# Padding ahead of four gate buffers and x2 in a fused RWKV attention and MLP kernel

**Profiler page.** One profiled execution on the slowest core, in us unless ns is written; L12 is line 12 of the kernel. 1 busy time (PEld: TensorE's weight loads), 2 busy tenths in 40 slices (PEclk: granted clock), 3 DMA queues, 4 the chain that ended last, 5 costly groups with the idle time before them and its releaser, 6 DMA issues.

```text
span 343.4 us, 8553 instructions
## 1 busy us (share of the span) xinstructions
PE 332.1 (97%) x3184; PEld 311.3 (91%) x3184; DVE 244.0 (71%) x529; ACT 141.6 (41%) x343; POOL 68.7 (20%) x152
## 2 busy tenths in 40 slices
PE   6888999999999999999999999999999999999996
PEld 6767868999998999999899999899999999998996
DVE  4988788999897777597767598687785612766222
ACT  2215765636474222374312275412374412754110
POOL 5654001242301132000324010332030100100100
PEclk9989999999999999999999999999999999999999
DMA  9956825923143320344521354140000100000101
GB/s 153 221 128 190 279 72 155 258 42 57 23 71 68 52 69 3 45 51 65 113 52 19 44 85 56 38 90 2 2 4 0 42 6 2 0 3 1 48 0 46
DMA packets 89251, 22.79 MB, mean 66 GB/s; under 512 B 83423, under 2 KB 87674, under 8 KB 89210
## 3 DMA queue, kind: packets, MB, share of 16 engines
q1 hardware_dynamic: 87984, 21.84, 31.4%
q10 hardware_dynamic: 1226, 0.41, 0.7%
HBM read 19.87 MB, written 2.36 MB: 65 GB/s over the span
## 4 chain that ended last, share of the span: by engine, by line
PE 90%; DVE 4%; ACT 1%; DMA 1%; issue 1%; POOL 1%; DVEq 0%; ACTq 0%; POOLq 0%
PE hid L621 14%; PE hid L625 12%; PE hid L622 12%; PE acc L633 7%; PE acc L634 7%; PE acc L641 4%; PE acc L640 3%; PE acc L1484 3%; PE pair_a L1405 3%; PE pair_a L633 2%; PE y_ps L1442 2%; PE pair_a L634 2%; PE pair_b L634 2%; PE pair_b L641 2%; PE pair_b L633 2%; PE pair_a L640 2%
## 5 line engine op out<-in xcount | busy, mean ns | idle before, releaser
L1071 ACT ACTIVATE g_hi<-hid 128x256 fp32r<-128x256 f32 x58 | 22.2, 384 | 93.9 <-PE acc L641 80.8
L621 PE MATMUL hid<-xc_hi,w_hi 128*128 128x256 f32 x216 | 54.8, 286 | 1.3 <-DVE xc_lo L1304 0.8
L1324 DVE SCALAR_TENSOR_TENSOR g_lo<-hid,g_hi 128x256 fp32r<-128x256 f32 x58 | 24.4, 420 | 43.0 <-ACT g_hi L1071 43.0
L622 PE MATMUL hid<-xc_hi,w_lo 128*128 128x256 f32 x216 | 52.9, 277 | 0.0
L1092 DVE SCALAR_TENSOR_TENSOR cg<-h_all,cols,cg 128x256 f32<-128x256 f32 x96 | 46.1, 481 | 8.5 <-ACT cg L1034 7.7
L621 PEld LDWEIGHTS hid<-xc_hi,w_hi 128*128 128x128 f32 x216 | 40.6, 188 | 3.9 <-ACT xc_hi L1063 1.5
L622 PEld LDWEIGHTS hid<-xc_hi,w_lo 128*128 128x128 f32 x216 | 40.6, 188 | 0.0
L633 PE MATMUL acc<-w_hi,g_hi 128*128 128x384 f32 x116 | 40.0, 345 | 0.0
L634 PE MATMUL acc<-w_lo,g_hi 128*128 128x384 f32 x116 | 39.1, 337 | 0.0
L621 PE MATMUL hid<-x_hi,win_hi 128*128 128x258 f32 (+1 forms) x144 | 38.5, 296 | 0.4 <-ACT x_hi L983 0.3
L622 PE MATMUL hid<-x_hi,win_lo 128*128 128x258 f32 (+1 forms) x144 | 36.7, 283 | 0.0
(11 more groups left out here) (196 smaller groups left out, 762.1 us busy)
## 6 DMA issues: line engine op xcount, KB each, us to landing
v_in<-in_v SPq DMA_DIRECT2D x12, 192.0 KB, 3.2
lent<-in_moe_w_ch SPq DMA_DIRECT2D x6, 384.0 KB, 5.3
lent<-in_moe_w_in SPq DMA_DIRECT2D x6, 256.0 KB, 4.6
lent<-in_moe_w_out SPq DMA_DIRECT2D x4, 384.0 KB, 6.9
w_two<-in_w SPq DMA_DIRECT2D x6, 192.0 KB, 5.7
k_two<-in_k SPq DMA_DIRECT2D x6, 192.0 KB, 5.2
bv<-in_k SPq DMA_DIRECT2D x6, 192.0 KB, 3.2
ruk<-in_r SPq DMA_DIRECT2D x6, 192.0 KB, 3.0
```

The lines of the kernel that those rows point to most:

```text
L621: pe.matmul(out_ps, wh, xh, start=i == 0, stop=False)
L622: pe.matmul(out_ps, wl, xh, start=False, stop=False)
L1071: act.activation(relu_parts(n, j)[0], hid[j % 2][:, 0:GP], ACT.Relu)\
L1324: dve.scalar_tensor_tensor(out=low, in0=hid[j % 2][:, 0:GP], scalar=0.0, in1=high.bitcast(F32), op0=ALU.max, op1=ALU.subtract).then_inc(s_ ...
```

**Old kernel.**

| what | value |
|---|---|
| time, median of 3 | 343.99 us (343.73 to 344.01) |
| the profiled execution's span | 343.4 us |
| TensorE matmul busy | 332.1 us (97%) |
| TensorE weight load busy | 311.3 us (91%) |
| VectorE busy | 244.0 us (71%) |
| ScalarE busy | 141.6 us (41%) |
| GpSimd busy | 68.7 us (20%) |
| mean granted TensorE clock | 0.995 |

**Reference program.**

```python
state = w_t * state + k_t v_t            # per head, y_t = r_t (state before + u * k_t v_t)
h = relu(x @ w_in)                       # 1536 rows, 384 -> 1024
c = conv over 3 neighbouring rows of h, weights conv_w
x2 = (h * sigmoid(c)) @ w_out            # 1024 -> 384
xn = layernorm(x2) * g_ln
out = x2 + relu(xn @ w_ch1) @ w_ch2      # 384 -> 1536 -> 384
```

**Patch.** A pad of 32 float32 (128 bytes in each partition) is declared ahead of each of `g_hi0`, `g_hi1` and `g_lo0`, and one of 16 (64 bytes) ahead of `g_lo1` and `x2`. The gate buffers then stand 128, 256, 384 and 448 bytes past a multiple of 512, where they stood at 0; the weight rows that move past them (`wout_hi`, `wout_lo`, `w2_hi`, `w2_lo`) stay at multiples of 512. The pads add up to 512 bytes ahead of `x2` and what follows it. No instruction, wait or semaphore is changed.

```diff
--- before.py
+++ after.py
@@ -124,10 +124,16 @@
         g_sb = [cg[:, (HBUFS + i) * GP:(HBUFS + i + 1) * GP] for i in range(2)]
 
         rows = g_sb[0][0:TAPS * JF + KD, 0:P]
-        g_hi = [sb(f"g_hi{i}", [P, GP], F32R) for i in range(2)]
-        g_lo = [sb(f"g_lo{i}", [P, GP], F32R) for i in range(2)]
-
-        x2 = sb("x2", [P, G, DM])
+        PADS = {"g_hi0": 32, "g_hi1": 32, "g_lo0": 32, "g_lo1": 16, "x2": 16}
+
+        def spaced(name, shape, dt=F32):
+            sb(f"pad_{name}", [P, PADS[name]])
+            return sb(name, shape, dt)
+
+        g_hi = [spaced(f"g_hi{i}", [P, GP], F32R) for i in range(2)]
+        g_lo = [spaced(f"g_lo{i}", [P, GP], F32R) for i in range(2)]
+
+        x2 = spaced("x2", [P, G, DM])
 
         xc = cg[:, 0:G * DM].rearrange("p (b n) -> p b n", b=G)
         stats = sb("stats", [P, G, 6])
```

**Effect.** Change in run time: +0.44%.

| | before | changed |
|---|---|---|
| median of 9 executions | 343.99 us | 345.41 us |
| lowest | 343.73 us | 345.24 us |
| ratio, 95% interval | | 1.0044 (1.0028 to 1.0059) |
| span of the profiled execution | 343.4 us | 343.5 us |

The account below looks back on a forecast made before the run. The prediction took TensorE, 90% of the chain that ended last, as the bound. Its one term, 588 x (0 to -1 ns), gave 0 to -0.6 us, taken as nearly nothing: 343.9 us, range 342.5 to 344.7 us.

Parts of the forecast that it names:

- the forecast of no change: Whole kernel: 343.9 us predicted, with chance 0.72 for a time within 0.2%.
- The new places bring the second products no gain: Products with gate buffers stationary: 337 ns with g_hi, 337 with mid_hi, 336 with late_hi, so nearly nothing expected.
- the 588 second products: 240 in the convolution's block, 348 in the channel mix; the only place of action, 0.59 us per ns on each.
- the sum: Over products that use a gate buffer: 588 x (0 to -1 ns), that is 0 to -0.6 us, nearly nothing taken.
- keep their place mod 512: Buffers behind x2 move by 512 bytes in all, so their place mod 512 was said to stay.
- a place can cost 6 ns: Faster rival: gate buffers pay 6 ns at 0, 588 x 6 ns is 3.5 us, 340.4 us; faster by over 0.2%: 0.18.
- Slower would need the vector engines' writes to collide with the reads: Slower rival: a buffer at a new place collides with vector engines' writes; no row speaks for it; chance 0.10.
- The range of 342.5 to 344.7 us: Whole kernel: the range given around the predicted 343.9 us.

**Why the forecast of no change was wrong, point by point.**

The main cause of the 1.4 us is a slower rhythm of matmuls that the change doesn't touch. The first products of the channel mix (weights stationary, 256 columns of its input xc moving) come in 72 blocks of nine, and from one start to the next they take about 113 or about 118 ns. 44 of the blocks stand right behind matmuls on a gate buffer; of these, 2 are slow with the gate buffers at their old places and 39 with them moved, and together they take 45.19 and 46.65 us. That is 1.46 of the 1.66 us by which the traces of these two kernels differ over all matmuls. The other 28 blocks take 31.70 and 31.72 us, the second products (the gate buffers stationary, a weight row of 384 columns moving) make up 0.22 us, and all other matmuls are the same within 0.04 us.

- *The new places bring the second products no gain.* Right. They last 337 ns on g_hi in both kernels, and six of them at the end take 1.04 us before and 1.05 us after. Reading this off the buffers that already stood elsewhere (337 and 336 ns on mid_hi and late_hi) was sound.
- *The change can act only in the 588 second products, each ns on them worth 0.59 us.* This is the step that failed. It took the matmuls whose operands move as the only ones that can change. With the gate buffers moved, the six second products ahead of a block take 170 174 176 175 182 174 ns or 181 174 177 176 173 178 ns in place of 175 179 173 174 173 174 ns. The single steps shift by up to 9 ns and the six together by only 3 or 11 of 1,048 ns, so that the mean duration stays at 337 ns on g_hi and rises from 335 to 338 ns on g_lo. But the next block starts with its first weight load 172 or 175 ns ahead of its matmul in place of 170 or 171, and runs in the slower rhythm for eight or nine steps. The 648 first products were left at nothing in the sum, and they are the term that was missing: 1.48 us measured, as 5 ns on half of them would give (1.6 us).
- *The buffers behind x2, xc among them, keep their place mod 512, so nothing comes from them.* The premise was right: with 512 bytes ahead of x2 alone the kernel took 343.83 us, and with the gate buffers moved and xc left where it was 345.75 us. The conclusion "nothing" wasn't, since the products on xc ran in another rhythm all the same.
- *The first products take 277 ns with xc moving (channel mix) and 283 with x moving (the convolution's block), so a place can cost 6 ns.* A right reading put to the wrong use. It was taken for a gain that the gate buffers might make. Moving xc from 192 to 352 bytes past the weight rows (mod 512), where x begins, brought 281 to 282 ns and 347.5 us, so the place of the first products' moving rows does change their speed. That x is slower by its place is not settled by this: with the first of its four buffers at 192 its steps fell by 0.9 ns only. That xc was at a favourable place, with a slower rhythm next to it, is what a careful look at the spread of that row could have told: already in the kernel before 18 of 72 blocks were nearer to 118 than to 113 ns.
- *Slower would need the vector engines' writes to collide with the reads.* The side was possible, the mechanism wrong. With both g_lo buffers moved by 192 bytes the kernel took 345.28 us and 60 blocks were slow; with both moved by 384 bytes, and written by the same instructions, all matmuls together took as long as with the buffers unmoved (336.90 against 336.92 us). In the changed kernel's trace steps of 119 and 117 ns also stand where neither VectorE nor ScalarE is at work. The Trainium skill, in "SBUF — State Buffer", section "Who interferes with whom", lists no conflict between TensorE and the engines that write here; this case's runs agree with that. The same skill says in "TensorE: Matmul & The Clock Gate", section "Step-by-step: what each phase is for", that weight loads and moving rows have ports of their own and don't take bandwidth from each other. Taken alone that leaves the places of the two nothing to act on, and here the measurement decides: with xc moved from 192 to 352 the same 648 matmuls took 80.02 in place of 76.82 us. Whether the two reads meet, or the moving rows are slower at that place by themselves, no run here shows.
- *The range of 342.5 to 344.7 us.* Too narrow on the slow side by 0.7 us, since it was built on the second products alone.

That the rhythm goes with the entry is borne out in twelve kernels with xc at its old place: of 528 blocks right behind a g_lo matmul, 517 go by the lead of their first weight load (fast at 167 to 171 and at 176 to 180 ns, slow at 165 to 166 and at 172 to 175); the 11 others stand next to the edge between 171 and 173 ns, with start times known to 1 ns. The bounds were read from these traces, though one forecast ahead of its run came true: with both g_lo buffers at 384 the blocks behind g_lo would be fast (41 of 44 were). Shown is that the places of the gate buffers cause the loss, by way of the blocks right behind them. That the lead itself is the cause, and not a sign of it, isn't shown, and why places in SBUF act on the steps at all was not tried and stays open.

**What to carry to other kernels.**

In this kernel, where TensorE is busy without gaps and every matmul has its own weight load, moving a buffer changed the speed of matmuls that don't use it. So look at the start-to-start times of the block behind, and at whether they have one value or two, before calling a change of places neutral. A list of steps in a quiet stretch of the trace shows in a few lines what means by group hide (337 ns before and after, and 280 for 277). If one place is good, as 192 bytes here, change it last and measure each neighbour's move against it: the places of the gate buffers tried here cost between nothing and 1.6 us at full clock, and none gained more than some 0.1 us.

**What the hardware showed beyond that.**

- One shape of matmul, 128 by 128 against 256 columns at the 2.4 GHz level, has steps of 113, 118 or about 120 ns by where its moving rows stand and how it was entered.
- With xc at 352 the steps repeat a pattern of six unequal values (121 117 125 115 124 118, then 121 117 125 ns again), in eight blocks in a row at the end of the kernel, the same to the ns. These rhythms are not noise.
- With xc at 192 the fast and the slow lead alternate: 165 to 166 ns slow, 167 to 171 fast, 172 to 175 slow, 176 to 180 fast, so bands some 4 to 5 ns wide. They hold for 517 of 528 blocks.
- A stretch of 3.4 us at TensorE's lower level (1.2 GHz) near 22 us cost the kernel before 1.6 us. TensorE had been busy for 16.8 of the first 22 us; in the profiled execution of the kernel with x2 and xc alone moved, which kept the full clock, for 17.6. Such a stretch comes in some executions and not in others.
